# First expert of a routed layer in two parts: rows of two token groups, then the rows of the third

### What does this kernel compute?

```python
x = attn(q, k, v, proj)                      # hashed attention: keys of the query's own bucket only
x = moe(x, w_in, w_out)                      # (1536, 512) -> 2048 -> 512, hard-swish between
logits = x @ w_gate                          # 8 experts
noisy = logits + log1p(exp(x @ w_noise)) * noise
top2 = argpartition(-noisy, 2)[:, :2]        # two experts per token
w = softmax over the two
for e in range(8):
    for k in range(2):
        mask = top2[:, k] == e
        h = maximum(x[mask] @ w1[e], 0)      # (rows, 512) @ (512, 1024)
        out[mask] += w[mask, k] * (h @ w2[e])
```

### What does the change do?

Expert 0 becomes two turns. The early turn takes up to 288 rows (3 tiles of 96) of the first two groups, loaded as soon as those groups' low-expert rows lie in `x_sorted`; the late turn takes up to 128 rows of the third group. The early turn's first steps stand, on each engine, among the steps of the third group's routing. VectorE reads the weights and tokens of the early rows (`roles`) ahead of its share of saving the third group's output (`save_x1`). In the late turn the first product has 128 moving columns, and the second has the rows stationary and 512 moving columns, without transposes back. Rows over 288 or over 128 go to the overflow tiles at the end, as rows over 400 did before. The loading of the second expert's weight pieces moves to steps 3 to 6 and 8 to 11 of the early and late turn. The diff, cut:

```diff
+    EARLY_TILES, EARLY_ROWS = 3, 96
+    CAP_EARLY, CAP_LATE = EARLY_TILES * EARLY_ROWS, P
+    CAP_MORE = CAP_EARLY + CAP_LATE - CAP
+    OV0 = -(-(NE * CAP + CAP_MORE) // P) * P
...
-    EU = NE * ECH
+    TURNS = NE + 1
+    EU = TURNS * ECH
     PIECES = 8
...
+        def tiles_of(v):
+            return {0: (EARLY_TILES, EARLY_ROWS), 1: (1, P)}.get(v, (ETILES, TP))
...
         def hidden(n):
-            e, f = divmod(n, ECH)
-            if e == NE - 1:
+            v, f = divmod(n, ECH)
+            if v == TURNS - 1:
                 return lastT_h[:, f, :], lastT_l[:, f, :]
-            return hT_h[:, n % 2, :], hT_l[:, n % 2, :]
+            return hT_h[:, n % 2, 0:width(v)], hT_l[:, n % 2, 0:width(v)]
+        SPLIT_AT = {3: 8, 4: 9, 5: 10, 6: 11, 8: 12, 9: 13, 10: 14, 11: 15}
+        def piece_in(n):
+            return SPLIT_AT.get(n) if n < 2 * ECH else n if n < EU - ECH else None
+        def x_chunks(n):
+            v, f = divmod(n, ECH)
+            if v == 0 or v + 1 == TURNS:
+                return (), ()
+            return ((0, 1), (2, 3)) if f == ECH - 2 else ((), ())
...
-            def load_rows(e):
-                rows = x_sorted[e * CAP:(e + 1) * CAP, :].rearrange("(p i) d -> p i d", p=TP)
+            def load_rows(v):
+                if v == 1:
+                    for half in range(2):
+                        at = slice(half * P // 2, (half + 1) * P // 2)
+                        sp.dma_start(xs[at, 0, :], x_sorted[CAP_EARLY + half * P // 2:CAP_EARLY + (half + 1) * P // 2, :]) \
+                            .then_inc(xs_loaded, 16)
+                    return
+                first = CAP_MORE + expert_of(v) * CAP
+                rows = x_sorted[first:first + CAP, :].rearrange("(p i) d -> p i d", p=TP)
                 for half in range(2):
...
@@ -599,22 +656,29 @@
             over_moe1(sp, moe1_step)
-            sp.wait_ge(low_scattered, 16 * NT)
-            load_rows(0)
-            sp.wait_ge(xs_loaded, 32)
+            sp.wait_ge(early_scattered, 16 * EARLY)
+            sp.dma_start(xs_early[0:EARLY_ROWS], x_sorted[0:CAP_EARLY, :].rearrange("(p i) d -> p i d", p=EARLY_ROWS)) \
+                .then_inc(early_loaded, 16)
+            sp.wait_ge(xT_ready, MCH)
+            sp.wait_ge(meta_ready, 1)
             for k in range(PIECES, PIECES + 4):
+                load_piece(k)
+            sp.wait_ge(low_scattered, 16 * (NT - EARLY))
+            load_rows(1)
+            for k in range(PIECES + 4, 2 * PIECES):
                 load_piece(k)
             extra = overflow_tiles(sp)
             sp.wait_ge(high_scattered, 16 * NT)
-            for e in range(NE - 1):
-                if e >= 1:
-                    for k in range(PIECES * (e + 1), PIECES * (e + 1) + 4):
+            for v in range(1, TURNS - 1):
+                if v >= 2:
+                    for k in range(PIECES * v, PIECES * v + 4):
                         load_piece(k)
-                sp.wait_ge(xT_ready, MCH * (e + 1))
-                sp.wait_ge(meta_ready, e + 1)
-                load_rows(e + 1)
-                for k in range(PIECES * (e + 1) + 4, PIECES * (e + 2)):
-                    load_piece(k)
+                sp.wait_ge(xT_ready, MCH * (v + 1))
+                sp.wait_ge(meta_ready, v + 1)
+                load_rows(v + 1)
+                if v >= 2:
+                    for k in range(PIECES * v + 4, PIECES * (v + 1)):
+                        load_piece(k)
             sp.wait_ge(y_scattered, 16 * ETILES * NE)
...
             pool.wait_ge(slots_ready, 2)
             for t in range(EARLY):
-                scatter_rows(t, sl_lo, low_scattered)
+                scatter_rows(t, sl_lo, early_scattered)
             for t in range(EARLY):
...
-            pool.wait_ge(xs_loaded, 32)
             for t in range(EARLY, NT):
                 scatter_rows(t, sl_hi, high_scattered)
...
+            def y_copy(v):
+                act.wait_ge(downs_done, (v + 1) * ECH)
+                if v == 0:
                     act.wait_ge(high_scattered, 16 * NT)
                 else:
-                    act.wait_ge(y_ready, e * ETILES)
+                    act.wait_ge(y_ready, y_turned(v))
                 for c in range(2):
-                    nc.scalar.copy(yT[:, c, :], banks[:, 2 + c, 0:CAP]).then_inc(yT_act, 1)
-            extra = overflow_tiles(act)
+                    nc.scalar.copy(yT[:, c, 0:width(v)], banks[:, 2 + c, 0:width(v)]).then_inc(yT_act, 1)
+            decay(1)
             for c in range(MCH):
                 x_high(0, c)
+            soft_log(1)
             relu_high(0)
+            top_ratio(1)
...
-                    y_copy(e)
+                v, f = divmod(n, ECH)
+                if n == ECH - 1:
+                    late_x_high()
+                if piece_in(n) is not None:
+                    high_piece(piece_in(n))
+                if f == ECH - 1 and v + 1 < TURNS and v != 1:
+                    y_copy(v)
                 if n + 1 < EU:
                     relu_high(n + 1)
...
-            rank(1, 0, 1)
...
+            def x_transpose(v, c):
+                if v == 0 and c == 0:
+                    pe.wait_ge(early_loaded, 16)
+                elif c == 0:
+                    pe.wait_ge(xs_loaded, 32 * v)
+                if v >= 2 and c >= 2:
+                    pe.wait_ge(xT_low, v * MCH + c - 1)
+                elif v == 2:
+                    pe.wait_ge(y_scaled, EARLY_TILES)
+                elif v >= 4:
+                    pe.wait_ge(y_scaled, first_tile(v - 2) + 3 + c)
+                tiles, n = tiles_of(v)
+                bank = c if v == 0 else 6 + c % 2
+                for i in range(tiles):
+                    last = nc.tensor.transpose(banks[:, bank, i * n:(i + 1) * n],
+                                               (xs if v else xs_early)[0:n, i, c * P:(c + 1) * P], ident[0:n, 0:n])
                 last.then_inc(xT_ready, 1)
-            def y_transpose(e, i):
+            def late_x_transpose():
+                pe.wait_ge(xs_loaded, 32)
+                for c in range(MCH):
+                    last = nc.tensor.transpose(banks[:, 6, c * P:(c + 1) * P], xs[:, 0, c * P:(c + 1) * P], ident)
+                last.then_inc(xT_ready, MCH)
...
                 pairs = []
                 for c in range(MCH):
                     high, low = (experts[:, weights_at(e, part) + c * EF + f * P:][:, 0:P] for part in range(2))
-                    xh, xl = (x[:, c * CAP:(c + 1) * CAP] for x in (xT_h, xT_l))
+                    xh, xl = (x[:, c * slab(v):c * slab(v) + width(v)] for x in (xT_h, xT_l))
                     pairs += [(high, xh), (high, xl), (low, xh)]
-                products(banks[:, n % 2, 0:CAP], pairs).then_inc(h_ready, 1)
...
+                hh, hl = hidden(n)
+                if v == 1:
+                    high, low = (experts[:, weights_at(e, 2 + part) + f * DM:][:, 0:DM] for part in range(2))
+                    ins = products(banks[:, 2, :], ((hh, high), (hh, low), (hl, high)), f == 0, f == ECH - 1)
+                else:
+                    for c in range(MCH):
+                        high, low = (experts[:, weights_at(e, 2 + part) + f * DM + c * P:][:, 0:P] for part in range(2))
+                        ins = products(banks[:, 2 + c, 0:w], ((high, hh), (low, hh), (high, hl)), f == 0, f == ECH - 1)
                 ins.then_inc(downs_done, 1)
-            extra = overflow_tiles(pe)
             for c in range(MCH):
                 x_transpose(0, c)
             expert_up(0)
             for n in range(EU):
-                e, f = divmod(n, ECH)
+                v, f = divmod(n, ECH)
                 if f < ECH - 1:
                     expert_up(n + 1)
-                if e >= 1 and f < 2:
-                    y_transpose(e - 1, 2 * f)
-                    y_transpose(e - 1, 2 * f + 1)
-                if f == ECH - 2 and e + 1 < NE:
-                    x_transpose(e + 1, 0)
-                    x_transpose(e + 1, 1)
-                if e + 1 < NE:
+                if v >= 1 and v != 2:
+                    for i in (2 * f, 2 * f + 1):
+                        if i < tiles_of(v - 1)[0]:
+                            y_transpose(v - 1, i)
+                ahead, behind = x_chunks(n)
+                for c in ahead:
+                    x_transpose(v + 1, c)
+                if n == ECH - 1:
+                    late_x_transpose()
+                if v + 1 < TURNS:
                     expert_down(n)
-                if f == ECH - 2 and e + 1 < NE:
-                    x_transpose(e + 1, 2)
-                    x_transpose(e + 1, 3)
-                if f == ECH - 1 and e + 1 < NE:
+                for c in behind:
+                    x_transpose(v + 1, c)
+                if n == 0:
+                    rank(1, 7, 6)
+                if f == ECH - 1 and v + 1 < TURNS:
                     expert_up(n + 1)
             pe.wait_ge(yT_act, 2 * (NE - 1))
...
-                nc.vector.memset(room, float(CAP))
```

(251 more changed lines are left out.)

45 lines of the change are left out of this document (8 added, 37 removed).

### What does the profiler show before the change?

How to read it: one execution, slowest core, us unless ns; L and a number is a source line. 1 busy time by engine, 2 the same in 40 slices (tenths; PEclk the granted TensorE clock), 3 DMA queues, 4 the chain that set the end, 5 groups by cost and what they waited for, 6 DMA issues and landing times.

```text
span 884.5 us, 13750 instructions
## 1 busy us (share of the span) xinstructions
PE 826.0 (93%) x4600; PEld 761.5 (86%) x4600; DVE 531.8 (60%) x1083; ACT 436.0 (49%) x829; POOL 287.1 (32%) x369
## 2 busy tenths in 40 slices
PE   3999999999989999999999991699999999999994
PEld 2999999999968888888888871699999999999983
DVE  3899999999955546444645664246455463545520
ACT  1889888888944446434544531234334333343310
POOL 3788778886530000000000053102230413224131
PEclk8999999999999999999999996699999999999997
DMA  7787779776255335323222332655464745546020
GB/s 208 183 233 216 208 197 272 203 215 156 86 181 192 97 97 187 96 86 103 72 96 93 98 143 109 216 166 165 139 203 138 235 148 178 172 149 188 21 78 28
DMA packets 60362, 133.89 MB, mean 151 GB/s; under 512 B 9464, under 2 KB 12792, under 8 KB 60304
## 3 DMA queue, kind: packets, MB, share of 16 engines
q1 hardware_dynamic: 51808, 113.47, 43.7%
q0 software_dynamic: 7680, 18.18, 6.1%
q10 hardware_dynamic: 816, 1.50, 0.7%
HBM read 80.87 MB, written 27.93 MB: 123 GB/s over the span
## 4 chain that ended last, share of the span: by engine, by line
PE 91%; DMA 3%; DVE 2%; issue 1%; ACTq 1%; ACT 1%; POOL 0%; SPq 0%; POOLq 0%; DVEq 0%
PE banks L1092 81%; PE banks L1140 7%; PE banks L1358 1%; PE banks L1345 1%; ACTq L865 1%; DMA xs<-x_sorted 1%; DMA k_lm<-bits 1%; DMA wi_raw<-in_moe_w_in_dram 1%; DMA k_raw<-in_k_dram 0%; PE banks L1260 0%; DMA x_sorted<-x_all,sl_lo 0%; POOL x_sorted L787 0%; DVE probs L1518 0%; PE banks L1309 0%; DVE pT_l L1463 0%
## 5 line engine op out<-in xcount | busy, mean ns | idle before, releaser
L1092 PE MATMUL banks<-xT_h,experts 128*128 128x400 f32 x512 | 144.3, 346 | 1.2 <-DVE xT_l L1463 1.2
L1092 PE MATMUL banks<-hT_h,experts 128*128 128x400 f32 x448 | 120.0, 349 | 0.0
L817 POOL DMA_INDIRECT out_dram<-y_sb,put_at x32 | 41.0, 1282 | 199.2 <-DVE y_sb L1862 148.0
L1518 DVE TENSOR_SCALAR_CACHE_REDUCE probs<-banks 128x768 f32<-128x768 f32 x96 | 91.9, 957 | 22.2 <-PE banks L1092 18.0
L1043 ACT ACTIVATE hT_h<-banks 128x400 fp32r<-128x400 f32 x56 | 28.3, 506 | 151.4 <-PE banks L1092 151.4
L894 ACT CAST pT_h<-banks 128x384 fp32r<-128x384 f32 x192 | 83.3, 485 | 35.3 <-PE banks L1140 35.0
L1463 DVE SCALAR_TENSOR_TENSOR pT_l<-banks,pT_h 128x384 fp32r<-128x384 f32 x192 | 97.1, 547 | 4.0 <-ACT pT_h L894 3.7
L787 POOL DMA_INDIRECT x_sorted<-x_all,sl_lo x12 | 13.0, 1079 | 265.6 <-issue 255.4
L885 ACT ACTIVATE probs<-probs,neg_max 128x768 f32<-128x768 f32 x96 | 91.1, 948 | 16.4 <-DVE probs L1518 15.8
L1092 PEld LDWEIGHTS banks<-xT_h,experts 128*128 128x128 f32 x512 | 96.2, 190 | 1.5 <-DVE xT_l L1463 1.5
L1819 DVE SCALAR_TENSOR_TENSOR hT_l<-banks,hT_h 128x400 fp32r<-128x400 f32 x56 | 32.2, 575 | 105.1 <-ACT hT_h L1043 105.1
(11 more groups left out here) (221 smaller groups left out, 1822.1 us busy)
## 6 DMA issues: line engine op xcount, KB each, us to landing
stage_all<-in_moe_w_dram SPq DMA_DIRECT2D x64, 512.0 KB, 3.9
wi_raw<-in_moe_w_in_dram SPq DMA_DIRECT2D x48, 256.0 KB, 2.9
wo_raw<-in_moe_w_out_dram SPq DMA_DIRECT2D x48, 256.0 KB, 2.7
x_sorted<-empty_row SPq DMA_DIRECT2D x7, 1548.0 KB, 6.6
xs<-x_sorted SPq DMA_DIRECT2D x16, 403.1 KB
k_hh<-k_pair_h SPq DMA_DIRECT2D x28, 192.0 KB
q_raw<-in_q_dram SPq DMA_DIRECT2D x8, 384.0 KB, 5.2
k_raw<-in_k_dram SPq DMA_DIRECT2D x8, 384.0 KB, 5.6
```

The source lines that it names most:

```text
L817: return nc.gpsimd.indirect_dma_start(out=out, out_offset=bass.IndirectOffsetOnAxis(ap=at, axis=0), in_=src, in_offset=None, bounds_check= ...
L1092: ins = mm(o, lhsT, rhs, start=first and n == 0, stop=last and n == len(pairs) - 1)
L1518: nc.vector.tensor_scalar(probs[i].rearrange("p (h n) -> p h n", h=2), banks[:, g % 2 * 2:g % 2 * 2 + 2, 0:HALF], MASKED, None, ALU.min, A ...
```

### How fast was the old version?

| | before |
|---|---|
| median of 3 runs | 886.14 us (885.68 to 887.26) |
| the profiled execution's own time | 886.59 us |
| span of its profile | 884.5 us |
| PE busy | 826.0 us, 93% |
| DVE busy | 531.8 us, 60% |
| ACT busy | 436.0 us, 49% |
| POOL busy | 287.1 us, 32% |
| chain that ended last | PE 91%, DMA 3%, DVE 2%, issue 1% |

### Faster or slower?

New time over old: 0.9925, so faster.

| | before | changed |
|---|---|---|
| median of 4 runs | 885.91 us (885.23 to 887.26) | 879.61 us (878.22 to 882.24) |
| ratio | | 0.9925, 95% interval 0.9907 to 0.9942 |
| the profiled execution's own time | 886.59 us | 882.24 us |
| span of its profile | 884.5 us | 880.3 us |
| PE busy | 826.0 us, 93% | 837.6 us, 95% |

The change makes the kernel 0.75% faster.

The account below looks back on a forecast made before the run. The prediction took routing to hold TensorE until the first expert product, and TensorE to set the pace from there to the end. A 19.5 us earlier start less 13 and 2 us gave 4.5 us gained: 881.6 us, range 873 to 893.

Parts of the forecast that it names:

- The main cause: Before the first expert product: TensorE waits 29.4 us for routing, and the change fills part of that gap.
- The start: First expert product on TensorE: would start near 544 us, 19.5 us earlier than before.
- VectorE would wait for the early rows: Before saving the last group: saving, gates and routing move back about 5 us, to about 539.
- transposes and splits: Between routing's end near 539 us and the first expert product near 544; priced at 4.9 us from the earlier profile.
- The added work: Expert 0 on TensorE: 48 us in two turns where one took 35, so 13 us more.
- the products of the late rows: Late turn on TensorE: 96 x 0.18 = 17 us of 128-column products, plus 5.6 us for the second product.
- The feared case: Late turn: 128-column products cost 0.233 us (22 us), early turn longer at low clock; about 888 us; slower overall given 0.30.
- The products of the early rows: Early turn on TensorE: 192 products at 0.131 us, scaled by columns, 25 us.
- the passage from the early rows: Between the early and late turns: splitting the late rows and refilling the pipeline cost about 2 us more.
- The sum: Whole kernel: 19.5 - 13 - 2 = 4.5 us gained, giving 881.6 us.

### Why was the prediction right?

**The main cause.** The kernel is faster because TensorE starts on the first expert 18.9 us earlier (544.74 us for 563.64) by using the time in which the last group is routed. With this overlap undone and the two turns kept, the kernel took 897.24 us, 17.7 us more than the changed kernel (by the ratios to the kernel before, as with the differences below) and 11 us more than the kernel before; of these 7.7 are added work and about 3.5 a later first product. Splitting the expert is a cost; only the overlap pays.

**The start was forecast well, its parts less so.** The prediction put the first product near 544 us, and it came at 544.74. It also saw that VectorE would wait for the early rows before it saves the last group, and took 5 us for that, with gates that end near 539; they ended at 541.2, 7.0 us later than before. With the early rows' columns read later the gates ended at 535.1, so that the wait cost 6.1 us, and 0.9 us were there without it. VectorE began its share of saving the group 3.9 us later than ACT began its own, and behind this pause of TensorE the granted clock was lower (0.61 from 535 to 540): the same 32 gate products took 4.87 us where they took 3.56 before. That the start came out right all the same is because transposes and splits took 3.6 us behind the gates and not 5. With the columns read later the kernel took 873.71 us, 6.3 us less: this one wait costs about as much as the whole change gains.

**The added work was taken too high.** The prediction charged 0.18 us for each 128-column product, the middle between a 128-column transpose at 0.122 and a 512-column product at 0.233, and so 17 + 5.6 = 22.6 us for the products of the late rows. One of their eight steps takes 2.03 us at the high clock, so eight take 16.2 us; its 128-column products cost 0.107 us each, on the mean of a step. The feared case, 128 columns as dear as 512, did not come. The products of the early rows cost 192 x 0.133 = 25.6 us at the high clock, as forecast (25); with their start at the lower clock the early turn took 28.05 us, but the first products of the kernel before began at the lower clock too (0.50 from 560 to 565). At the high clock that is 25.6 + 16.2 = 41.8 us where the one turn of before took 192 x 0.182 = 35: about 7 us more and not 13. With the overlap undone, and so without a wait between the turns, it took 78.4 us from the first product to the transposes for the third expert, and 70.8 in the kernel before: 7.7 more, which agrees.

**The wait between the turns was missed.** The prediction allowed 2 us for the passage from the early rows (the early turn) to the late ones (the late turn), for the split of the late rows and the refilling of the pipeline. What took the time was another wait: the copy of the early turn's result waits for the last scatter of the late rows, because its buffer lies over their source. In the profiled execution the late turn lost 6.35 us by it (26.47 us, where it takes 20.12 us when the copy has a buffer of its own). TensorE pauses about 2 us, and its granted clock falls from 1.00 to 0.50, the lower of its two levels, 1.2 GHz: the 128-column products, 0.111 us apart at the high clock, are then 0.213 us apart. With the buffer freed the clock stayed at 1.00 and the kernel took 875.59 us, 3.7 us less by medians. On this clock the Trainium skill ("TensorE: Matmul & The Clock Gate", "What's actually happening") says that the array runs throttled by default and activity releases it. The trace agrees as far as it goes: behind TensorE's pauses of 3.3, 2.6 and 1.8 us in the changed kernel, stretches of 5 us had a granted clock of 0.61, 0.66 and 0.50.

**The sum.** The step that was mis-sized is what is given back: the forecast had 13 us of work and 2 us between the turns, where the runs show 7.7 us for two turns undisturbed and 3.7 to 6.4 us for the wait between them and the low clock behind it. Given back were 14.6 us in the profiled execution, 15 in the forecast. The work was put too high and the wait was not seen, and the two errors cancelled: that 881.6 us came within 2 us of 879.61 is luck, while the main cause was foreseen.

### What carries over to other kernels?

To start work early inside another chain pays by the idle time that it fills, less the cost of splitting it; price both between the same two points of the traces before and after. Then look at what the early work makes others wait for: here one reading of small columns at the wrong place in VectorE's order held up the whole routing, and a buffer that lay over the source of a scatter stopped TensorE between the two parts. Mended alone, they gave 6.3 and 3.7 us, beside 6.3 us for the change itself; the two together were not run.

### What did the runs show of the hardware?

A scatter of 128 rows by index took 2.79 us to land with no weight load beside it (in the run with the overlap undone), and 8.53 us in the changed kernel, where four weight loads of 512 KB were issued from 566.2 us on, beside it (8.72 us with the early rows' columns read later, up to 8.8 us with a buffer of its own for the early turn's result). Of these weights the loads are issued from 542.2 and from 566.2 us; what stands at steps 3 to 6 and 8 to 11 of the two turns is their splitting. With the overlap undone the weight loads come later, and no scatter of this stretch took over 3.9 us. In the kernel before, four scatters from 559.6 us on stood behind four such loads from 558.7, and took 6.7 to 8.2 us; nothing waited for them there. The loads were not moved by themselves, so that they are the cause stays argued. The Trainium skill ("DMA: Bandwidth & Descriptors", "Anatomy of one DMA") gives, for a DMA issued from GpSimd, a fit of 2.0 us and the bytes at 436 GB/s, which for such a scatter of 128 x 2064 bytes is an estimate of 2.6 us; the quiet landing agrees, the crowded one is over three times that.

Products of 128 float32r columns, each with its own weight load, followed each other at 0.111 us at the high clock, where 288 columns took 0.133 us: scaled by columns from there they would have cost 0.059 us. The Trainium skill ("TensorE: Matmul & The Clock Gate", "Back-to-back issue gap") has about 81 ns for pairs of load and product at 128 columns; here it was 111 ns.
